# Reading a recurrent state with half-height products, and where the results lie in two accumulator banks

### Which function is being tuned?

```python
B, H, S, D = 4, 8, 768, 48
k_n = k / (np.linalg.norm(k, axis=-1, keepdims=True) + 1e-06)
for t in range(S):
    kt, vt, bt = k_n[:, :, t], v[:, :, t], beta[:, :, t, None]
    y[:, :, t] = np.einsum('bhd,bhde->bhe', q[:, :, t], state)
    v_old = np.einsum('bhde,bhd->bhe', state, kt)
    state = state + bt[:, :, :, None] * np.einsum('bhd,bhe->bhde', kt, vt - v_old)
# then a dense layer pair with SiLU (3072 x 384 -> 2048 -> 384),
# then a routed layer pair of 8 experts (384 -> 1024 -> 384) on the tokens with x @ w_skip > 0
```

### What does the change do?

`read` takes each head by itself: 64 rows of the keys against 64 rows and 48 columns of the state, in place of 128 rows against 96 columns for two heads. The results of even heads of both steps lie in bank 6, those of odd heads in bank 7, each step having one half (192 columns) of either bank. The subtraction reads both banks and waits for the products of both steps; so does `queries`. The read of an even step also waits until the outputs of both steps of the pair before have been taken.

```diff
-        r_ps = [psum[:, 6 + u, 0:HD] for u in range(2)]
-        y_ps = [x.rearrange("p (k c) -> p k c", k=KD) for x in r_ps]
+        r_ps = [psum[:, 6:8, HD // 2 * u:HD // 2 * u + HD // 2].rearrange("p e (h d) -> p h e d", d=D) for u in range(2)]
+        y_ps = [psum[:, 6 + u, 0:HD].rearrange("p (k c) -> p k c", k=KD) for u in range(2)]
@@ r_free(t)
-                after(pe, xt_lo_ready, t - 1)
+                after(pe, xt_lo_ready, t - t % 2)
@@ read(t, b), PE
                 for c in range(TURN):
                     for hp in range(HP):
-                        last = m(r_ps[u][block_rows(2 * hp, c), W * hp:W * hp + W], kq_t[t % NB][:, hp, C:2 * C][:, key_block(c)],
-                                 state[u][:, hp, :], start=c == 0, stop=True, skip_group_check=True)
+                        for e in range(2):
+                            rows = slice(DP * e, DP * e + DP)
+                            last = m(r_ps[u][block_rows(2 * hp, c), hp, e, :], kq_t[t % NB][rows, hp, C:2 * C][:, key_block(c)],
+                                     state[u][rows, hp, D * e:D * e + D], start=c == 0 and u == 0, stop=True, skip_group_check=True)
@@ carry(t, b), PE
-                    last = m(r_ps[u][rows, head_cols(h)], bp[t % NB][:, h, C:2 * C][:, key_block(b)], u_sb[u][:, head_cols(h)],
-                             start=starts_row(t) and b == 1 and h % 2 == 0, stop=True, skip_group_check=True)
+                    last = m(r_ps[u][rows, h // 2, h % 2, :], bp[t % NB][:, h, C:2 * C][:, key_block(b)], u_sb[u][:, head_cols(h)],
+                             start=starts_row(t) and b == 1 and u == 0, stop=True, skip_group_check=True)
@@ queries(t), PE
-                pe.wait_ge(r_ready[u], r_count(t, 3))
+                for v in range(2):
+                    pe.wait_ge(r_ready[v], r_count(t, 3))
@@ rest(t, b), DVE
-                dve.wait_ge(r_done[u], r_count(t, b))
-                d.tensor_tensor(rest_sb[u][:, :], kv_t[t % NB][:, 1, :], r_ps[u], ALU.subtract).then_inc(r_ready[u], 1)
+                for v in range(2):
+                    dve.wait_ge(r_done[v], r_count(t, b))
+                v, left = (x.rearrange("p (h e d) -> p h e d", h=HP, e=2) for x in (kv_t[t % NB][:, 1, :], rest_sb[u][:, :]))
+                d.tensor_tensor(left, v, r_ps[u], ALU.subtract).then_inc(r_ready[u], 1)
```

### What did one profiled run look like?

How to read it: one execution, slowest core, us unless ns; L and a number is a source line. 1 busy time by engine, 2 the same in 40 slices (tenths; PEclk the granted TensorE clock), 3 DMA queues, 4 the chain that set the end, 5 groups by cost and what they waited for, 6 DMA issues and landing times.

```text
span 801.1 us, 28740 instructions
## 1 busy us (share of the span) xinstructions
PE 768.9 (96%) x12073; PEld 703.8 (88%) x12073; DVE 567.4 (71%) x1503; ACT 359.8 (45%) x1024; POOL 110.5 (14%) x287
## 2 busy tenths in 40 slices
PE   5968999999999999999999999999999999999996
PEld 3547898999889999899999999999999989999996
DVE  7988888778577786778877687754423577777762
ACT  3733533534335343443434535253443555555551
POOL 1000000001010010101001010010102144344453
PEclk9989999999999999999999999999999999999999
DMA  8772121222312223122230211211015446666610
GB/s 286 231 239 69 29 74 49 89 68 68 96 29 68 69 68 101 42 68 75 69 95 23 68 49 67 69 43 48 22 48 172 133 135 210 234 209 206 208 30 32
DMA packets 48094, 79.83 MB, mean 100 GB/s; under 512 B 5840, under 2 KB 35498, under 8 KB 47968
## 3 DMA queue, kind: packets, MB, share of 16 engines
q1 hardware_dynamic: 44544, 73.07, 28.3%
q0 software_dynamic: 3424, 4.93, 2.1%
HBM read 67.05 MB, written 13.19 MB: 100 GB/s over the span
## 4 chain that ended last, share of the span: by engine, by line
PE 70%; issue 10%; DVE 8%; DMA 5%; POOL 5%; ACT 1%; POOLq 1%; SPq 0%; DVEq 0%; ACTq 0%
PE psum L1071 9%; PE psum L1047 9%; PE psum L1073 8%; PE psum L1072 8%; PE psum L1048 8%; PE psum L1049 8%; DMA out<-kv_t,ids_all 4%; PE psum L904 3%; DVE bp L1409 3%; PE psum L966 2%; PE psum L870 2%; PE psum L951 2%; PE psum L924 2%; POOL idle L703 2%; PE psum L1020 2%
## 5 line engine op out<-in xcount | busy, mean ns | idle before, releaser
L1047 PE MATMUL psum<-xt_hi,w_hi 128*128 128x256 f32 x768 | 225.3, 293 | 2.3 <-DVE xt_lo L1585 1.0
L1048 PE MATMUL psum<-xt_lo,w_hi 128*128 128x256 f32 x768 | 217.1, 283 | 0.0
L1049 PE MATMUL psum<-xt_hi,w_lo 128*128 128x256 f32 x768 | 216.9, 282 | 0.0
L1223 ACT ACTIVATE h_raw<-psum 128x256 f32<-128x256 f32 x192 | 73.6, 383 | 309.8 <-PE psum L1049 308.3
L1475 DVE TENSOR_TENSOR h_lo<-h_raw,h_hi 128x256 fp32r<-128x256 f32 x192 | 81.5, 425 | 147.5 <-ACT h_hi L1224 146.9
L1047 PEld LDWEIGHTS psum<-xt_hi,w_hi 128*128 128x128 f32 x768 | 144.8, 189 | 9.7 <-issue 2.2
L1049 PEld LDWEIGHTS psum<-xt_hi,w_lo 128*128 128x128 f32 x768 | 145.7, 190 | 0.0
L1048 PEld LDWEIGHTS psum<-xt_lo,w_hi 128*128 128x128 f32 x768 | 145.1, 189 | 0.0
L1071 PE MATMUL psum<-w_hi,h_hi 128*128 128x394 f32 x384 | 138.3, 360 | 1.1 <-DVE h_lo L1475 1.1
L1073 PE MATMUL psum<-w_hi,h_lo 128*128 128x394 f32 x384 | 131.1, 341 | 0.0
L1072 PE MATMUL psum<-w_lo,h_hi 128*128 128x394 f32 x384 | 131.1, 341 | 0.0
(11 more groups left out here) (188 smaller groups left out, 1083.7 us busy)
## 6 DMA issues: line engine op xcount, KB each, us to landing
kq_t<-kq SPq DMA_DIRECT2D x24, 512.0 KB, 3.3
bp<-moe_w SPq DMA_DIRECT2D x24, 512.0 KB, 4.8
kv_t<-kv SPq DMA_DIRECT2D x24, 384.0 KB, 3.1
bp<-moe_w SPq DMA_DIRECT2D x24, 384.0 KB, 4.0
kd<-kq SPq DMA_DIRECT2D x20, 256.0 KB, 3.3
x_table<-x_sb SPq DMA_DIRECT2D x13, 392.0 KB, 3.1
out<-x_sb SPq DMA_DIRECT2D x12, 384.0 KB, 3.5
dg<-moe_w SPq DMA_DIRECT2D x8, 384.0 KB, 3.9
```

Of the source, the lines that this page charges most:

```text
L1047: m(out, hi, x_hi, start=first, stop=False)
L1048: m(out, hi, x_lo, start=False, stop=False)
L1049: return m(out, lo, x_hi, start=False, stop=last)
L1223: a_.activation(h_raw[i % 2][:, :], up_ps[i % 2][:, 0:G2], ACT.Silu)
```

### How long did it take before?

| | before |
|---|---|
| time, median of 3 runs | 803.75 us (803.52 to 808.16) |
| the profiled execution: its time, its span | 802.89 us, 801.1 us |
| mean granted PE clock | 0.991 |
| PE busy | 768.9 us (96%) |
| DVE busy | 567.4 us (71%) |
| ACT busy | 359.8 us (45%) |
| chain that ended last | PE 70%, issue 10%, DVE 8%, DMA 5%, POOL 5% |

### Did it help?

Change in run time: +0.41%.

The kernel after takes 807.08 us (median of 20 runs, 805.64 to 809.40) against 803.63 us (802.59 to 808.16) for the kernel before. The ratio is 1.0041, interval 1.0031 to 1.0052: 2.5 to 4.2 us slower, a small loss and a clear one. The profiled execution after took 807.07 us, with a span of 805.4 us.

The account below looks back on a forecast made before the run. The prediction took the changed part to be bound by PE's time for its products. 0.8 us gained in reads less 0.6 us lost to waits left 0.2 us; a possible finer pitch pulled slightly down: 803.0 us, range 799.5 to 806.5.

Parts of the forecast that it names:

- Reads: Ten pairs of state reads on PE: 128 instructions at 10.8 ns, 1.38 us, 0.08 us less per pair, 0.8 us gained.
- a pitch of issue common to all small products: PE reads: 10.8 ns, seen between 64-row products of 32 columns, taken as the pitch at which small products are issued.
- Steady part free of new cost: Steady pairs: DVE's even-step subtraction waiting for both steps' products costs nothing, as it starts after both reads anyhow.
- the way to the other side: PE reads: no overlap or starved PE keeps 22.8 ns; ten pairs lose 15 us, 818 us; over 1% slower, chance 0.08.
- The first pair: First pair, nothing fills PE: subtraction waits about 0.3 us more in each of three stages, some hidden, 0.6 us lost.

### Why was the prediction wrong?

I forecast 803.0 us (799.5 to 806.5), no change that can be measured. The kernel took 807.08 us, 3.3 us slower by the ratio 1.0041. The supply of PE's code, which the sum put at nothing, made most of the miss; a mis-sized term for the first pair made the rest.

1. **Reads, right in size.** The step said that a pair of reads, 128 small matmul instructions at the 10.8 ns seen in 64-row products of 32 columns, would take 1.38 us in place of 1.46, 0.8 us gained in all. The ten pairs took 13.5 in place of 14.6 us, 1.1 us less; undisturbed pairs took 1.36 us. My reason for it, a pitch of issue common to all small products, was wrong: cut by columns only, with 128 rows, the same number of instructions took 1.81 us a pair. It takes 64 rows and eight products abreast to get 1.36 us.

2. **Steady part free of new cost, wrong, the main cause.** The sum took the reads as if what follows them were untouched. PE's code comes in packets of 16 KB, 256 instructions. After the change a pair of reads is 256 instructions (128 matmuls and their weight loads) in about 1.3 us, and in some pairs 128 more for small products of keys come right behind. At 127 us one packet held only 1.43 us of work, PE entered the next one 3.85 us after it, and stood still for the 2.42 us between. In the old kernel the next packet came no sooner (3.95 us), but the work was 3.57 us and the stall 0.38 us. In all runs such stalls lie where one packet of 256 instructions ends, and end 1.2 to 1.6 us after the next has arrived. Such stalls grew from 1.8 to 3.7 us. With nine large matmul instructions put between the reads and those small products, and nothing else changed, the new kernel lost its loss: 804.73 us, ratio 0.9996 in place of 1.0041, 3.6 us less, and the stalls shrank to 0.8 us. The same move in the old kernel brought nothing (ratio 1.0008). And shifting where the packets begin, by tiny products at the start, left the stretch from the first read to the experts at 580.3 to 580.9 us in the old kernel but moved it between 581.7 and 589.1 us in the new one: that the loss is 3.3 us and not more is luck of where the packets fall. I had named a starved PE as the way to the other side, but as a uniform 22.8 ns pitch in the reads, worth 15 us; it shows as a few long stalls, worth 2 to 4 us.

3. **The first pair, right in kind, too small.** The step said 0.6 us for three subtractions that wait 0.3 us longer, part of it hidden. The first subtraction did move by 0.34 us (1.02 us after the start of the products that it waits for, in place of 0.68). But the pair took 23.3 us in place of 21.8, 1.5 us more. The waits alone, put in the old kernel, gave 23.2 us there, and over all profiles the pair is 1.3 us longer with them, so nearly all of it is theirs. The sum missed that nothing is hidden (PE waits 0.42 us before the second solve, where it did not wait), and that this pair runs in good part at 1.2 GHz (a granted clock of 0.50 for 10.2 us or more), where the same products take longer (a group of solves in the old kernel 0.89 us, against 0.58 us at 2.4 GHz). With the old layout and waits in this pair alone the new kernel went from a ratio of 1.0041 to 1.0017, 1.9 us; the two intervals just overlap.

4. **What adds up and what stays open.** By the profiles: 1.5 us in the first pair, 1.1 us from the first read to the experts (1.1 us gained by the reads, 2.2 us lost, of which 1.9 us are stalls), 0.2 us in the experts: 2.8 us, against 2.5 to 4.2 us measured. This sum is rough, since two profiles of one and the same kernel differed by 1.7 us in the longest of these stretches; the size of the main cause rests on the 3.6 us between median times. The profile after also has 1.5 us more before the first solve, where the instructions are the same; that stretch was 53.8 to 57.0 us in several kernels with the same instructions there, so I count it to neither.

### What carries over to other kernels?

Cutting products into smaller ones that run abreast must be priced twice: by what the group itself takes, and by how much work is left in each packet of code that PE fetches. Here 256 instructions that held less than some 3.2 to 4.0 us of work left PE idle for the rest; nine large matmul instructions between two dense groups gave the gain back, at no cost that could be measured. A single placement of the code can mislead: with both kernels shifted alike, by up to 192 instructions, the loss in the steady part was between 1.1 and 8.8 us. And before two buffers are laid side by side in shared banks, look for the stage that has nothing to fill the engine: the common wait costs there its full length, and keeping the old layout for that stage alone recovers it.

### What did the runs show of the hardware?

- PE's code comes in packets of 16 KB, 256 instructions each, about one per 8 us on average here. In the traces all 52 longer stalls for issue past the first pair lie at one place of a 256-instruction cycle, and PE went on 1.2 to 1.6 us after a packet had arrived. In the kernels before and after, PE entered the packet behind a stall 3.2 to 4.0 us after the one before it; a packet with 1.43 us of work cost a stall of 2.42 us, and the longest stall in any run was 2.83 us.
- Such idle time may bring the lower clock: after the stall of 2.83 us at 131.6 us, in the new kernel with 16 tiny products ahead, the granted clock was at 1.2 GHz for 3.4 us (windows of PE below). Stalls of 2.42 us in the new kernel and 2.68 us in the one with 64 tiny products were not followed by it.

```profile
129.00:135.80 6.80, 3.98 (x205) 1.00 0.22 63
135.80:139.30 3.50, 3.50 (x74) 0.51 0.00 0
139.30:145.00 5.70, 5.70 (x111) 1.00 0.01 3
```

- Small float32 products of 48 columns went at 10.6 ns a matmul instruction in eight tiles of 64 x 32, at 14.1 ns in four tiles of 128 x 32, and those of 96 columns in four tiles at 22.8 ns. Halving the columns alone took 38% off an instruction and doubled their number: a loss.
- A bunch of small products between large ones cost some 0.19 us beside its own time (0.27 us before it in place of 0.18, 0.22 us behind it in place of 0.12); splitting one bunch in two threw away the gain of the reads.
- Products of different row groups into one bank and the same partitions must not run together; that is why the change puts even and odd heads in different banks. The Trainium skill says so ("PSUM — Partial Sum Buffer", section "PSUM bank collisions raise a hardware error"); no run here tried it.
